# Mixing the second layer's up weights inside the last chunk of the first layer

### What does this kernel compute?

```python
x = attention(q, k, v)                # 4 x 8 heads, 576 tokens, window 64, head_dim 64 -> (2304, 512)
h = x @ moe_w_in;  x = max(0.01 * h, h) @ moe_w_out         # layer 1: 512 -> 2048 -> 512
h = x @ moe2_w_in; y = (h * cos(h)) @ moe2_w_out            # layer 2: 512 -> 2048 -> 512
```

### What does the change do?

The up weights of layer 2 are mixed in layer 1's last chunk, four products to a step from step 1 to step 12 (49 products: seven groups, in the order 2 to 7, then 0), and the eighth group (1) in window 0. VectorE makes the sums and the low parts, ScalarE the high parts; GpSimd makes none. The 49 products all go through one buffer, `mixed[0]` (over up weights of layer 1 that have been used), and each product is stored to DRAM by a DMA of its own of 256 KB. Raw up weights are loaded in pairs (512 KB) to buffers of their own. Groups 0 and 1 stay on chip; groups 2 to 7 are read from DRAM in the first token chunk too. In the loop over steps ScalarE makes its four high parts after the step's own work; VectorE makes the low parts of those four at the end of the next step.

```diff
-UNITS2 = ([("down", 0), ("down", 1), ("up", 0), ("up", 1)] + [("down", t) for t in range(2, 13)]
-          + [("up", 2), ("up", 3), ("down", 13), ("down", 14), ("up", 4), ("up", 5), ("down", 15)]
-          + [("up", t) for t in range(6, FT)])
+MIX_ORDER = (2, 3, 4, 5, 6, 7, 0, 1)
+MIX_FIRST = 1
+MIX_STEPS = 12
+MIX_PER = 4
+RAWS = 3
...
+def mixed_units(step):
+
+    t = step - MIX_FIRST
+    if t < 0 or t >= MIX_STEPS:
+        return range(0)
+    return range(t and MIX_PER * t + 1, MIX_PER * t + MIX_PER + 1)
+
+
+def summed_groups(step):
+
+    return [u // PRODUCTS for u in mixed_units(step + 1) if u % PRODUCTS == 0]
...
-        ws = at("ws", AT_QK + 8 * KT * BIG + 12 * KH * HALF + 4 * BIG, [P, 2, KH, P])
+        mix_places = (AT_QK + 4 * KT * BIG, AT_QK + 4 * KT * BIG + 8 * BIG, AT_QK + 8 * KT * BIG + 12 * KH * HALF)
+        raw2 = [at(f"raw2_{k}", place, [P, 2, 2, KH, P]) for k, place in enumerate(mix_places)]
+        ws = [at(f"ws{k}", mix_places[k] + 8 * DM, [P, 2, KH, P]) for k in range(2)]
...
+        def raw_loads(t):
+            return 16 * ((2 * FT + t) // WSTAGES + 1)
+
+        def mix_blocks(k):
+
+            raw, sums = raw2[k % RAWS], ws[k % 2]
+            return raw[:, 0, 0], raw[:, 0, 1], raw[:, 1, 0], raw[:, 1, 1], sums[:, 0], sums[:, 1]
+
+        def mix_source(k, e):
+
+            a11, a12, a21, a22, s1, s2 = mix_blocks(k)
+            return (a11, s2, a12, a21, s1, a22, a12)[e]
+
+        def mix_target(k, e):
+            return mixed[1 if k == FP - 1 else 0][:, e]
...
+            def load_pair(k):
+                if k < RAWS:
+                    sp.wait_ge(pv_done, NPAIRS)
                 else:
-                    sp.wait_ge(w2_freed, u - WSTAGES + 1)
-                kind, t = UNITS2[u]
-                src = w_in if kind == "up" else w_out
-                sp.dma_start(w_raw[:, u % WSTAGES, :], src[FT + t]).then_inc(w_raw_in[u % WSTAGES], 16)
+                    sp.wait_ge(mixed_done, PRODUCTS * (k - RAWS + 1))
+                if k == 2:
+                    sp.wait_ge(x_ready, KT * N1)
+                t = FT + 2 * MIX_ORDER[k]
+                sp.dma_start(raw2[k % RAWS][:].rearrange("p t h k f -> p t (h k f)"),
+                             w_in[t:t + 2].rearrange("t p f -> p t f")).then_inc(raw2_in[k % RAWS], 16)
+
+            def load_down(t):
+                if t < WSTAGES:
+                    sp.wait_ge(w_ready, 2 * FT)
+                else:
+                    sp.wait_ge(down2_w_done, t - WSTAGES + 1)
+                sp.dma_start(w_raw[:, t % WSTAGES, :], w_out[FT + t]).then_inc(w_raw_in[t % WSTAGES], 16)
...
-            def store_mixed(i):
-                sp.wait_ge(mixed_done, PRODUCTS * (i + 1))
-                sp.dma_start(mixed_dram[i], mixed[i % 2][:].bitcast(F32)).then_inc(mixed_stored[i % 2], 16)
+            def store_mixed(u):
+                k, e = divmod(u, PRODUCTS)
+                if k > 0:
+                    sp.wait_ge(mixed_stored[e], 16 * k)
+                sp.wait_ge(mixed_done, u + 1)
+                sp.dma_start(mixed_dram[MIX_ORDER[k], :, e], mix_target(k, e).bitcast(F32)).then_inc(mixed_stored[e], 16)
...
             def load_mixed(q):
                 sp.wait_ge(product_done, PRODUCTS * (q - 1))
-                sp.wait_ge(mixed_stored[q % 2], 16 * (FP // 2))
+                if q == 3:
+                    for e in range(PRODUCTS):
+                        sp.wait_ge(mixed_stored[e], 16 * FP)
                 sp.dma_start(mixed[q % 2][:].bitcast(F32), mixed_dram[q % FP]).then_inc(mixed_in[q % 2], 16)
...
+            load_pair(0)
+            load_pair(1)
             load_x2(0)
+            load_pair(2)
             store_y(N1 - 2)
-            for u in range(UNITS2.index(("up", 4))):
-                load_unit(u)
-            store_mixed(0)
-            load_unit(UNITS2.index(("up", 4)))
-            load_unit(UNITS2.index(("up", 5)))
-            load_unit(UNITS2.index(("down", 15)))
+            for t in range(WSTAGES):
+                load_down(t)
+            for j in range(MIX_FIRST + 1, MIX_FIRST + MIX_STEPS + 1):
+                for u in mixed_units(j - 1):
+                    store_mixed(u)
+                    k, e = divmod(u, PRODUCTS)
+                    if e == PRODUCTS - 1 and k + RAWS < FP:
+                        load_pair(k + RAWS)
+                if j + 2 < FT:
+                    load_down(j + 2)
+            for e in range(PRODUCTS):
+                store_mixed(PRODUCTS * (FP - 1) + e)
+            load_mixed(2)
             store_y(N1 - 1)
-            store_mixed(1)
+            load_mixed(3)
             load_x2(1)
-            for i in range(2, FP):
-                if i < FP - 1:
-                    load_unit(UNITS2.index(("up", 2 * i + 2)))
-                    load_unit(UNITS2.index(("up", 2 * i + 3)))
-                store_mixed(i)
+            for i in range(4, FP):
+                load_mixed(i)
...
-            sum_x(0, range(4))
+            sum_x(0)
             for j in range(1, FT - LEAD):
                 split_down(j - 1)
-                if j == 2:
-                    sum_w(0)
-                    split_mixed(0)
                 if j in XC_STEPS:
                     split_x(0, XC_STEPS.index(j))
-            for q in range(FP - 1):
-                sum_w(q + 1)
-                split_mixed(q + 1)
-                if q == 0:
-                    split_down(13)
-                    split_down(14)
-                if q == 1:
-                    split_down(15)
-                if 2 <= q <= 5:
-                    sum_x(1, range(q - 2, q - 1))
+            for t in range(FT - LEAD - 1, FT):
+                split_down(t)
...
-                if c == 0:
-                    pe.wait_ge(mixed_done, PRODUCTS * i + e + 1)
-                elif e == 0:
-                    pe.wait_ge(mixed_in[q % 2], 16 * ((q - FP) // 2 + 1))
+                if q < 2:
+                    pe.wait_ge(mixed_done, PRODUCTS * (FP - 2 + q) + e + 1)
+                elif e == P1:
+                    pe.wait_ge(mixed_in[q % 2], 16 * (q // 2))
...
                         down2_hi(j - 1)
-                        if j == 2:
-                            act.wait_ge(up_done, FT * (N1 - 1) + 4)
-                            for e in range(PRODUCTS):
-                                mixed_hi(0, e)
+                        for u in mixed_units(j):
+                            mixed_hi(u)
...
+            def mixed_hi(u):
+                k, e = divmod(u, PRODUCTS)
+                if e == P1:
+                    act.wait_ge(w2_sums_done, 3 * k + 3)
                 if e == P3:
-                    act.wait_ge(w2_last_sum_done, i + 1)
-                act.activation(mixed[i % 2][:, e, 0], source, ACT.Copy).then_inc(mixed_hi_done, 1)
+                    act.wait_ge(w2_last_sum_done, k + 1)
+                if u == 0:
+                    act.wait_ge(up_done, FT * (N1 - 1) + 4)
+                elif u == PRODUCTS * (FP - 1):
+                    act.wait_ge(up_done, FT * N1)
+                elif u >= PRODUCTS and k < FP - 1:
+                    act.wait_ge(mixed_stored[e], 16 * k)
+                act.activation(mix_target(k, e)[:, 0], mix_source(k, e), ACT.Copy).then_inc(mixed_hi_done, 1)
...
+                if q == 0:
+                    act.wait_ge(mixed_done, PRODUCTS * (FP - 1))
+                if q == 1:
+                    act.wait_ge(mixed_done, PRODUCTS * FP)
...
+                    if n == N1 - 1:
+                        for u in mixed_units(j - 1):
+                            mixed_lo(u)
+                        for k in summed_groups(j):
+                            sum_w(k)
+
+            def sum_w(k):
+
+                a11, a12, a21, a22, s1, s2 = mix_blocks(k)
+                dve.wait_ge(raw2_in[k % RAWS], 16 * (k // RAWS + 1))
+                if k >= 2:
+                    dve.wait_ge(mixed_done, PRODUCTS * (k - 1))
+                dve.tensor_tensor(s1, a21, a22, ALU.add).then_inc(w2_sums_done, 1)
+                dve.wait_ge(w2_sums_done, 3 * k + 1)
+                dve.tensor_tensor(a21, a11, a21, ALU.subtract).then_inc(w2_sums_done, 1)
+                dve.tensor_tensor(s2, s1, a11, ALU.subtract).then_inc(w2_sums_done, 1)
+
+            def mixed_lo(u):
+                k, e = divmod(u, PRODUCTS)
+                w = mix_target(k, e)
+                dve.wait_ge(mixed_hi_done, u + 1)
+                dve.tensor_tensor(w[:, 1], mix_source(k, e), w[:, 0].bitcast(F32), ALU.subtract).then_inc(mixed_done, 1)
+                if e == P2:
+                    _, a12, _, _, _, s2 = mix_blocks(k)
+                    dve.wait_ge(mixed_done, u + 1)
+                    dve.tensor_tensor(a12, a12, s2, ALU.subtract).then_inc(w2_last_sum_done, 1)
...
+                if q == 0:
+                    mixed_lo(PRODUCTS * (FP - 1) + P1)
+                    mixed_lo(PRODUCTS * (FP - 1) + P6)
                 add_u3(q)
+                if q == 0:
+                    mixed_lo(PRODUCTS * (FP - 1) + P2)
```

(91 more changed lines are left out.)

### What does the profiler show before the change?

One profiled execution on the slowest core, in us unless ns is written; L12 is line 12 of the kernel. 1 busy time (PEld: TensorE's weight loads), 2 busy tenths in 40 slices (PEclk: granted clock), 3 DMA queues, 4 the chain that ended last, 5 costly groups with the idle time before them and its releaser, 6 DMA issues. The chain is left out here.

```text
span 862.3 us, 13240 instructions
## 1 busy us (share of the span) xinstructions
PE 843.8 (98%) x5022; PEld 718.4 (83%) x5022; DVE 409.5 (47%) x619; ACT 409.7 (48%) x865; POOL 314.9 (37%) x511
## 2 busy tenths in 40 slices
PE   7899999999999999999999899999999999999998
PEld 5789877887778777788888788988898988899896
DVE  5565444324542454423111547566565465654554
ACT  4676433334333333323534666576553564644533
POOL 2665245404542055505845477856030006000000
PEclk8999999999999999999999999999999999999999
DMA  7666111202112111023213375343462332532401
GB/s 224 199 202 217 39 53 53 91 13 89 53 53 77 63 53 40 2 72 111 73 50 123 118 293 199 110 192 150 165 238 86 111 147 86 217 112 86 172 1 73
DMA packets 32318, 97.12 MB, mean 113 GB/s; under 512 B 2944, under 2 KB 5888, under 8 KB 29184
## 3 DMA queue, kind: packets, MB, share of 16 engines
q1 hardware_dynamic: 32256, 96.28, 32.3%
HBM read 72.16 MB, written 24.12 MB: 112 GB/s over the span
## 5 line engine op out<-in xcount | busy, mean ns | idle before, releaser
L641 PE MATMUL y_ps<-g_both,w_down 128*128 128x512 f32 (+1 forms) x960 | 213.0, 370 | 0.2 <-DVE g_both L1137 0.2
L690 PE MATMUL h_ps<-xc,mixed 128*128 128x384 f32 x1008 | 204.5, 338 | 6.3 <-ACT h L923 3.1
L690 PEld LDWEIGHTS h_ps<-xc,mixed 128*128 128x128 f32 x1008 | 180.5, 188 | 23.6 <-issue 6.8
L641 PEld LDWEIGHTS y_ps<-g_both,w_down 128*128 128x128 f32 x960 | 167.2, 188 | 32.2 <-issue 2.8
L624 PE MATMUL h_ps<-x_hi,w_up 128*128 128x512 f32 (+1 forms) x640 | 185.8, 375 | 0.0
L433 POOL COPY probsT<-probs 32x128 f32<-32x128 f32 x336 | 110.4, 329 | 174.5 <-DVE probs L1072 93.1
L711 PE MATMUL y_ps<-w_down,g 128*128 128x512 f32 x576 | 155.9, 394 | 0.2 <-DVE g L1206 0.2
L1137 DVE TENSOR_TENSOR g_both<-g_raw,g_both 128x512 fp32r<-128x512 f32 (+1 forms) x80 | 59.0, 738 | 166.0 <-ACT g_both L846 166.0
L624 PEld LDWEIGHTS h_ps<-x_hi,w_up 128*128 128x128 f32 x640 | 114.6, 189 | 22.1 <-issue 2.8
L624 PE MATMUL h_ps<-x_lo,w_up 128*128 128x512 f32 (+1 forms) x320 | 118.2, 369 | 0.0
L711 PEld LDWEIGHTS y_ps<-w_down,g 128*128 128x128 f32 x576 | 106.2, 188 | 13.6 <-DVE g L1206 0.6
(11 more groups left out here) (92 smaller groups left out, 783.8 us busy)
## 6 DMA issues: line engine op xcount, KB each, us to landing
mixed<-mixed_w SPq DMA_DIRECT2D x16, 1792.0 KB, 7.5
mixed_w<-mixed SPq DMA_DIRECT2D x8, 1792.0 KB, 6.6
qk_sb<-qk SPq DMA_DIRECT2D x36, 288.0 KB, 3.9
v_sb<-values SPq DMA_DIRECT2D x36, 256.0 KB, 3.7
w_raw<-w_in SPq DMA_DIRECT2D x32, 256.0 KB, 4.5
w_raw<-w_out SPq DMA_DIRECT2D x32, 256.0 KB, 3.0
x<-layer_out SPq DMA_DIRECT2D x3, 1536.0 KB, 11.5
layer_out<-y_out SPq DMA_DIRECT2D x4, 1024.0 KB, 5.2
```

The source lines that it names most:

```text
L641: mm = pe.matmul(y_ps[m // 2][:, m % 2, 0:width], w_down[:, j, w, cols], g_both[:, r, g, 0:width], start=j == 0 and a == 0, stop=j == FT - ...
L690: mm = pe.matmul(h_ps[:, e % 2, 0:HALF], mixed[q % 2][:, e, w, kt], xc[:, e, x, kt], start=e in OPENS and kt == 0 and a == 0, stop=kt == K ...
```

### How fast was the old version?

| what | before |
|---|---|
| time, median of 3 (lowest to highest) | 866.14 us (864.68 to 866.6) |
| the profiled execution: its own time / its span | 864.12 us / 862.3 us |
| TensorE busy (matmul) | 843.8 us, 98% of the span |
| VectorE, ScalarE, GpSimd busy | 409.5, 409.7, 314.9 us |
| TensorE's granted clock | 0.996 of 2.4 GHz |
| layer 1's last chunk, about | 392 to 467.5 us of the span |
| first token chunk of layer 2 (windows 0 to 7), about | 467.5 to 592 us |
| GpSimd busy, 420 to 460 us / 500 to 560 us | 21.0 of 40 / 45.4 of 60 us |
| TensorE busy, 400 to 460 / 460 to 540 us | 60.0 of 60 / 73.7 of 80 us |
| all issued DMA traffic, 392 to 468 us | 5.8 MB, mean 76 GB/s |

### Faster or slower?

Slower: a run takes 1.3% more time than it did.

| | before | after |
|---|---|---|
| time, median (lowest to highest) | 865.41 us (864.64 to 866.6), 4 runs | 876.35 us (875.21 to 877.34), 4 runs |
| span of the profiled execution | 862.3 us | 874.0 us |
| VectorE / ScalarE / GpSimd busy | 409.5 / 409.7 / 314.9 us | 452.6 / 410.4 / 246.0 us |

The ratio is 1.0129, 95% interval 1.0114 to 1.0144: slower by 11 us, just above the 876.0 us that the prediction gave as its upper end.

The account below looks back on a forecast made before the run. TensorE was taken to bound the kernel: 866.1 us, less 5.0 for waits won in layer 2's first windows, plus 8 lost through ScalarE's lateness, gave 869.0 us, range 860.5 to 876.0; slower by over 0.2% had 0.52.

Parts of the forecast that it names:

- Taking the mixing out of the windows returns 5.0 us: Layer 2's first windows: without the mixing there, TensorE's waits of 2.34, 1.73 and 0.88 us go, returning 4.95 us.
- A loop from VectorE's low part over the store to ScalarE: Last chunk of layer 1: one turn takes 5.2 us, or 5.95 with xc, in a quiet machine, against a 5.44 us step.
- some 20 MB of other traffic: Last chunk of layer 1: the products' stores run with about this much other DMA traffic.
- GpSimd and the traffic add 0.6 us: Loop in the last chunk: other traffic and GpSimd working beside VectorE were estimated to lengthen it by 0.6 us.
- TensorE loses ScalarE's lateness less 1.2 us of slack: Entry to layer 2: ScalarE about 9 us late, slack about 1.2 us at window 0's first copy, TensorE loses about 8.
- The opposite case given: Last chunk: stores land in 2.4 us, VectorE isn't slowed, all waits are won, 861.5 us; faster by over 0.2% had 0.33.

### Why was the prediction wrong in size?

The prediction named the right mechanism and the right direction, 3 us slower, and the kernel was 11 us slower. Main cause of the measured outcome: ScalarE's last high part of each step overwrites a product whose store follows a low part that VectorE makes only late in the same step. That loop takes 6.4 to 7.2 us a step, where TensorE needs 5.44; over the last chunk ScalarE comes 14.6 us late, and TensorE stands and then runs at 1.2 GHz. With VectorE's low parts and sums moved to the start of the step, and nothing else changed, the kernel took 858.57 us in place of 876.35: the position alone costs 17.8 us.

- **"Taking the mixing out of the windows returns 5.0 us" was right.** With the loop broken the kernel is 6.1 us faster than the one before (858.57 against 864.71 us on the same chip; the interval of the ratio, 0.9901 to 0.9956, allows 3.8 to 8.6). The three waits of 2.34, 1.73 and 0.88 us were gone; 1.6 us in window 1 stayed.
- **"A loop from VectorE's low part over the store to ScalarE" was right.** Without the 42 stores the kernel took 863.83 us, 12.5 us less. The store was priced well: 2.4 us from the kernel's last store, 2.5 us measured (median), at 251 GB/s of traffic. The "some 20 MB of other traffic" is nearly all there was, the stores included: from 392 to 480 us 19.25 MB moved, of which the 45 stores are 11.8 MB.
- **"GpSimd and the traffic add 0.6 us" is the step that failed.** It was a guess for two things at once, with no row behind its size. The traffic added nothing that this turn shows: its store took 2.16 us with its issue, less than the 2.4 of the sum. GpSimd added 1.0 us in every step (VectorE's first mixed low part about 1.5 us, alone 0.41) and another 0.6 us in steps where its split of the xc block (the second layer's input) ran beside VectorE (VectorE's own low part of layer 1 1.29 us, alone 0.69). One turn of the loop from the end of one of ScalarE's copies to the next, read from the trace: 1.33 (own low part) + 1.43 (mixed low part) + 2.16 (store, with its issue) + 0.32 (high part) + 0.73 (xc copy) + 1.24 (the next tile's two copies) = 7.21 us; the prediction had 6.55 with its allowance. So ScalarE was 14.6 us late, not 9. When GpSimd's splits of the down weights were cut to 16 columns, VectorE's larger group of low parts fell from a mean of 723 to 423 ns and the kernel to 867.49 us.
- The Trainium skill, "SBUF — State Buffer", section "SBUF: two separate sides", says that a VectorE operation with two SBUF inputs and a GpSimd operation that reads SBUF share one pair of ports as an exclusive lock that is held for a whole instruction. The traces agree in the main: a low part of 0.41 us that began 0.21 us after a GpSimd operation of 1.98 us took 2.06 us and ended 0.29 us after it.
- **"TensorE loses ScalarE's lateness less 1.2 us of slack" was wrong by the slack and left out the clock.** ScalarE's first copy in window 0, for which TensorE's third product there waits, had to wait 3.29 us for VectorE's last low parts and came 15.9 us late, 1.3 us more than ScalarE itself. That used up the slack: the product started 14.9 us late (92.8 us after the chunk's first copy, about 77.9 in the kernel before). After its waits of 4.97 and 3.39 us TensorE's granted clock was 0.50, 1.2 GHz, and six matmuls took 2.29 us in place of 1.30. That is the other 2.9 of the 17.8 us. It was put to the test: with matmuls of zeros in those waits the clock stayed at 2.4 GHz and the kernel took 873.33 us, 3.0 us less (2.6 by the two traces up to window 1). The prediction had 8 us for the whole loss and nothing for the clock.
- **A second loop was overlooked.** The seventh high part of a group waits for VectorE's fourth sum, made late in the same step too: 15.8 us of ScalarE's waits, beside 22.1 us for stores. With GpSimd made to wait for the first low part, which won 8.3 us, ScalarE still waited 13.4 us for that sum, and with the stores left out 19.7 us, and it was still 3.2 us late. No run takes out this loop alone, so its share of the time stays open; moving the low parts and sums to the start of the step takes out both.
- **The opposite case given (861.5 us if VectorE isn't slowed beside GpSimd)** was too low by its own terms: seven turns of 5.95 us against 5.44 still lose 3.6 us, less 1.2 of slack, so about 863.5. No run took away all of GpSimd's share alone. With its splits of the down weights cut short and ScalarE's xc copy ahead of the high parts, and the loop as it was, the kernel took 860.18 us.

### What carries over to other kernels?

When work is spread over the steps of a loop that another engine paces, write down each wait whose releaser stands in the same step, add the whole turn, and compare it with the step: a loop 1 to 1.8 us too long, eleven times, cost more than the whole change could return, though VectorE, ScalarE and GpSimd were all busy less than two thirds of the time there. Price VectorE's operations with two SBUF inputs as they are beside GpSimd: the operation's own time plus what is left of GpSimd's instruction (in three rows here that estimate gave 1.43, 1.65 and 2.18 us, measured 1.29, 1.51 and 2.06). Put them where only the engine's own slack pays for it. The remedy was the order of one engine's list: the same work, done at the start of the step, made the kernel 17.8 us faster.

### What did the runs show of the hardware?

- A store of 256 KB landed in 2.5 us (median) whether the DMA engines moved 251 or 298 GB/s, but in 2.9 us in a kernel that moved 282 (GpSimd's splits cut short and ScalarE's xc copy first); why is not shown. With 298 GB/s in the chunk TensorE's steps stayed at 5.44 us to the hundredth.
- VectorE's 256-column subtraction took 0.41, 1.3 to 1.5 or 2.06 us, by whether GpSimd ran nothing, its split of the down weights (1.29 us) or its split of the xc block (1.98 us) at the time. It went both ways: the split of the down weights took 1.75 us, not 1.29, where it came up while VectorE's own low part was under way (start 432.93, VectorE busy to 433.52). ScalarE's copies of the same data took 0.40 to 0.42 us throughout.
- TensorE's granted clock was 0.50 around its first product after a wait of 4.97 us, 0.93 as the mean of the next 4 us, most of which it spent waiting, and 0.50 again after a wait of 3.39 us. From 440 to 460 us, with waits of 0.88 and 1.50 us, it stayed at 1.00. The Trainium skill, "TensorE: Matmul & The Clock Gate", section "What's actually happening", knows only two levels of the clock, 1.2 and 2.4 GHz; stretches that read 0.50 and 1.00 agree, and 0.93 is then the mean of a stretch with both in it.
